# Linear attention ahead of two mixtures of experts: 64-token halves, x turned and gated in one product, and gated rows in memory

## What was changed

Attention works in two halves of 64 tokens within a tile, and each of its four kinds of product is made of 16 matmuls on 64x64 parts of the array, where there were 8 matmuls on larger parts or of 128 columns. The state is kept for each half, the product k times v of the next tile is made a tile ahead, and the mask needs 64 columns for each head. The four gate products, four transposes and one sum of a tile are replaced by four products with 144 columns, x against the identity with the gate weights beside it; ScalarE copies x and the gate parts out. The choice of the expert and the gate itself are worked out in rounds of three tiles during attention, x rows are multiplied by the gate on ScalarE before they are stored, and eight row buffers take the place of two. So no gate is gathered later, and the logits and slot weights have no gate factor. The q, k and v of a tile come in one transfer of 1 MB (8 KB in a row for each partition) through five buffers, where two of 512 KB went through three. The zero row of x is stored at the start. The loops over batches are unrolled.

```diff
...
-                if isinstance(i, int) and i == 0:
-                    sp.dma_start(const[:, 0:N_FIRST], const_h[:, 0:N_FIRST]).then_inc(s_const, 16)
-                    sp.dma_start(wg[:, :, :], wg_h).then_inc(s_wg, 16)
-                    sp.dma_start(const[:, N_FIRST:N_TURN], const_h[:, N_FIRST:N_TURN]).then_inc(s_turn, 16)
...
+            sp.dma_start(qkv[0][:, 2:4, :], qkv_h[0][:, 2:4, :]).then_inc(s_kv0, 16)
+            sp.dma_start(qkv[0][:, 0:2, :], qkv_h[0][:, 0:2, :]).then_inc(s_in[0], 16)
+            load_in(1)
+            sp.dma_start(yscale[:, :, :], yscale_h).then_inc(s_ysc, 16)
+            sp.dma_start(gw144[:, :, :], gw_h).then_inc(s_gw, 16)
+            for i in range(2, NB):
+                load_in(i)
+            sp.wait_ge(s_z, 1)
+            sp.dma_start(x_d[0:P, :], acc[:, :]).then_inc(s_x0, 16)
+            sp.dma_start(const[:, N_FIRST:N_TURN], const_h[:, N_FIRST:N_TURN]).then_inc(s_turn, 16)
             sp.dma_start(phi[:, :, :], phi_h).then_inc(s_phi, 16)
             sp.dma_start(const[:, N_TURN:], const_h[:, N_TURN:]).then_inc(s_rest, 16)
-
-            def load_round(r_):
-                for par in range(NB):
-                    sp.wait_ge(s_av, NB * r_ + par + 1)
-                    load(NB * r_ + par + NB, par)
             def load_w1(e_, p):
...
+                    decay_k(i + 2)
             def gather_x(i, s):
                 at = idx[0:SUB, cols(i, s)] if isinstance(i, int) else gidx[0:SUB, s:s + 1]
                 pool.sem_inc(s_alone_pool, 1)
                 pool.indirect_dma_start(xg[0:SUB, s, :], None, x_d, bass.IndirectOffsetOnAxis(ap=at, axis=0)).then_inc(s_xg[s], 16)
-
-            def gather_g(i, s):
-
-                at = idx[0:SUB, cols(i, s)] if isinstance(i, int) else gidx[0:SUB, s:s + 1]
-                pool.sem_inc(s_alone_pool, 1)
-                pool.indirect_dma_start(gx[0:SUB, s:s + 1], None, g_d, bass.IndirectOffsetOnAxis(ap=at, axis=0)).then_inc(s_gx, 16)
             def scatter_logits(i, s):
...
-                if i < MAIN:
-                    if i == 0:
-                        pool.wait_ge(s_gst, 16)
-                    else:
-                        pool.wait_ge(s_pT, i)
-                    for s in range(NS):
-                        gather_g(i, s)
             n = count_of(pool)
...
-                act.wait_ge(s_xst[par], 16 * n_stored)
+            def x_keep(i):
                 act.wait_ge(s_xt, i + 1)
-                act.activation(xrow[par][:, :], bank[5][:, :], ACT.Copy).then_inc(s_gev, 1)
-                act.wait_ge(s_gev, i + 2)
-                act.dma_start(x_d.rearrange("(i p) m -> i p m", p=P)[i], xrow[par][:, :]).then_inc(s_xst[par], 16)
-                act.wait_ge(s_gs, i + 1)
-                act.activation(lg[:, i:i + 1, :] if isinstance(i, int) else lg[:, bass.ds(i, 1), :],
-                               bank[6][:, 0:16].unsqueeze(1), ACT.Copy).then_inc(s_lg, 1)
-
-            with act.Fori(0, BATCH) as bt:
-                for c in range(CH):
-                    keep(bt * CH + c, c % 2, bt * (CH // 2) + c // 2 + 1)
-                    if c == 3:
-                        for p in range(NP):
-                            with act.If(bt == p):
-                                w1_high(0, p)
+                if i >= NX:
+                    act.wait_ge(s_xst[i % NX], 16 * (i // NX))
+                act.activation(xraw[i % NX][:, :].rearrange("p (b k d) -> p b k d", b=2, k=2),
+                               xbank[:, :, 0:2 * GW].rearrange("p b (k d) -> p b k d", d=GW)[:, :, :, 0:P], ACT.Copy).then_inc(s_xe, 1)
+                if i >= 2 * ROUND:
+                    act.wait_ge(s_pk, picked("lg", i // ROUND - 2))
+                act.activation(lgp[:, i % (2 * ROUND), :, :].rearrange("p (b k) d -> p b k d", b=2),
+                               xbank[:, :, 0:2 * GW].rearrange("p b (k d) -> p b k d", d=GW)[:, :, :, P:GW], ACT.Copy).then_inc(s_lg, 1)
+
+            def pick_exps(r_):
+                at = slice(ROUND * r_, ROUND * (r_ + 1))
+                act.wait_ge(s_pk, picked("lgs", r_))
+                act.activation(ex[:, at, :], lgs[:, at, :], ACT.Exp).then_inc(s_pe1, 1)
+                act.wait_ge(s_pk, picked("og", r_))
+                act.activation(eog[:, at], og[:, at], ACT.Exp, scale=-1.0).then_inc(s_pe2, 1)
+
+            def x_store(i):
+                act.wait_ge(s_pk, picked("g", i // ROUND))
+                act.wait_ge(s_xe, i + 1)
+                act.activation(xraw[i % NX][:, :], xraw[i % NX][:, :], ACT.Copy, scale=g[:, i:i + 1]).then_inc(s_gd, 1)
+                act.wait_ge(s_gd, i + 1)
+                act.dma_start(x_d.rearrange("(i p) m -> i p m", p=P)[i + 1], xraw[i % NX][:, :]).then_inc(s_xst[i % NX], 16)
+
+            for i in range(T):
+                if i - 2 * ROUND >= 0:
+                    x_store(i - 2 * ROUND)
+                if i % ROUND == 1 and i > ROUND:
+                    pick_exps(i // ROUND - 1)
+                x_keep(i)
+                if i in W1_TILES:
+                    w1_high(0, W1_TILES.index(i))
+            for i in range(T - 2 * ROUND, T - ROUND):
+                x_store(i)
+            pick_exps(T // ROUND - 1)
+            for i in range(T - ROUND, T):
+                x_store(i)
             act.activation(const16[:, 2 * P + T:], const[:, C_IOTA:C_IOTA + P], ACT.Copy)
             act.wait_ge(s_rest, 16)
             act.activation(const16[:, 0:2 * P + T], const[:, C_TRI:C_TRI + 2 * P + T], ACT.Copy).then_inc(s_c16, 1)
-            act.wait_ge(s_gt, T + 1)
-            act.activation(graw[:, :], bank[4][:, 0:P], ACT.Copy).then_inc(s_graw, 1)
...
                 dve.tensor_tensor(piece_of(w1_lo, p), piece_of(w1_raw, p), piece_of(w1_hi, p).bitcast(F32), ALU.subtract).then_inc(s_lo1, 1)
             dve.wait_ge(s_mask, 1)
...
-                        if c == 0:
-                            last = dve.tensor_copy(state[:, :, :], own)
-                        else:
-                            last = dve.tensor_tensor(state[:, :, :], own, sdec[:, :, :], ALU.add)
-                        last.then_inc(s_S, 1)
-                    if c == CH - 1:
-                        dve.wait_ge(s_hi1, bt + 1)
-                        at = bass.ds(bt * PIECE, PIECE)
-                        dve.tensor_tensor(w1_lo[:, at], w1_raw[:, at], w1_hi[:, at].bitcast(F32), ALU.subtract).then_inc(s_lo1, 1)
-                    if c == 0:
-                        dve.wait_ge(s_ysc, 16)
-                    dve.wait_ge(s_av, i + 1)
-                    by_bank = lambda t: t[:, :, :].rearrange("p (j b) t -> p j b t", b=2)
-                    dve.tensor_tensor(by_bank(xT), ybank[:, :, 0:2 * P].rearrange("p b (j t) -> p j b t", t=P), by_bank(yscale),
-                                      ALU.mult).then_inc(s_y, 1)
+            def state_second(i):
+                dve.wait_ge(s_kvd, i + 1)
+                own = sbank[:, 0, KV_AT].rearrange("p (a e) -> p a e", e=HD)
+                if i % CH > 0:
+                    dve.wait_ge(s_Sa, i // CH * (CH - 1) + i % CH)
+                    dve.tensor_tensor(st_b[i % 2][:, :, :], own, st_a[i % 3][:, :, :], ALU.add).then_inc(s_Sb, 1)
+                else:
+                    dve.tensor_copy(st_b[i % 2][:, :, :], own).then_inc(s_Sb, 1)
+
+            def state_first(i):
+                if i % CH > 0:
+                    dve.wait_ge(s_sd, i // CH * (CH - 1) + i % CH)
+                    dve.tensor_tensor(st_a[i % 3][:, :, :], sbank[:, 1, KV_AT].rearrange("p (a e) -> p a e", e=HD), sdec[:, :, :],
+                                      ALU.add).then_inc(s_Sa, 1)
+
+            def masked(i):
+                by_n = lambda t: t[:, :, :].rearrange("p (n a) t -> p n (a t)", n=2)
+                dve.wait_ge(s_sc, i + 1)
+                if i + 1 < T:
+                    dve.wait_ge(s_kvd, i + 2)
+                dve.tensor_tensor(by_n(am[i % 2]), sbank[:, :, 0:256], by_n(mask), ALU.mult).then_inc(s_m, 1)
+
+            def y_keep(i):
+                by_bank = lambda t: t[:, :, :].rearrange("p (j b) (x t) -> p (b x) j t", b=2, x=2)
+                dve.wait_ge(s_av, i + 1)
+                if i == 0:
+                    dve.wait_ge(s_ysc, 16)
+                dve.tensor_tensor(by_bank(xT[i % 2]), ybank[:, :, 0:P].rearrange("p b (j t) -> p b j t", t=HALF), by_bank(yscale), ALU.mult).then_inc(s_y, 1)
+
+            def pick(r_, part):
+                at = slice(ROUND * r_, ROUND * (r_ + 1))
+                TE3 = [P, ROUND, NE]
+                l_, o_ = lg[:, at, 0:NE], lg[:, at, NE:2 * NE]
+
+                def done(name, ins):
+                    ins.then_inc(s_pk, 1)
+
+                def after(name):
+                    dve.wait_ge(s_pk, picked(name, r_))
+
+                hot_ = hot[:, :, at].rearrange("p e j -> p j e")
+                if part == 0:
+                    dve.wait_ge(s_lg, ROUND * (r_ + 1))
```

(219 more changed lines are left out.)

222 lines of the change are left out of this document (81 added, 141 removed).

## The computation

```python
def _attn_ref(q, k, v):
    gamma = 1.0 - 2.0 ** (-5.0 - np.arange(H))
    for t in range(S):
        state = gamma[None, :, None, None] * state + np.einsum('bhd,bhe->bhde', k[:, :, t], v[:, :, t])
        y[:, :, t] = scale * np.einsum('bhd,bhde->bhe', q[:, :, t], state)
    return y

def _moe_ref(x, w_gate, w_output_gate, w1, w2):
    logits = x @ w_gate
    e_idx = np.argmax(logits, axis=1)
    probs = softmax(logits)
    gate_w = probs[np.arange(N), e_idx]
    eom = 1.0 / (1.0 + np.exp(-(x @ w_output_gate)))
    for e in range(E):
        mask = e_idx == e
        h = np.maximum(x[mask] @ w1[e], 0.0)
        ye = h @ w2[e]
        out[mask] = gate_w[mask, None] * eom[mask, e, None] * ye
    return out

def _moe2_ref(x, phi, w1, w2):
    logits = x @ phi
    d = softmax(logits, over tokens)
    slot_input = (d.T @ x).reshape(E, 4, D)
    slot_out[e] = np.maximum(slot_input[e] @ w1[e], 0.0) @ w2[e]
    c = softmax(logits, over slots)
    return c @ slot_out

def reference(q, k, v, ...):
    x = attention out as rows (B * S, H * D)
    return _moe2_ref(_moe_ref(x, ...), ...)
```

## The kernel as it stood

| | before |
|---|---|
| time, median of 3 runs | 524.14 us (519.78 to 532.36) |
| span of the profiled execution | 524.5 us |
| TensorE matmul busy | 465.7 us (89%) |
| TensorE weight load busy | 350.5 us (67%) |
| VectorE busy | 214.1 us (41%) |
| ScalarE busy | 164.1 us (31%) |
| GpSimd busy | 133.8 us (26%) |
| moved by DMA | 131.25 MB, mean 250 GB/s |

### Profiler output for the unedited kernel

One profiled execution on the slowest core, in us unless ns is written; L12 is line 12 of the kernel. 1 busy time (PEld: TensorE's weight loads), 2 busy tenths in 40 slices (PEclk: granted clock), 3 DMA queues, 4 the chain that ended last, 5 costly groups with the idle time before them and its releaser, 6 DMA issues.

```text
span 524.5 us, 10518 instructions
## 1 busy us (share of the span) xinstructions
PE 465.7 (89%) x4254; PEld 350.5 (67%) x4254; DVE 214.1 (41%) x385; ACT 164.1 (31%) x338; POOL 133.8 (26%) x143
## 2 busy tenths in 40 slices
PE   6989999978778989997997998997989999679991
PEld 5768888855465768875875876785777777323561
DVE  4545656558110133352442434533434343425342
ACT  2232322322221444333333424423423432201141
POOL 2303333301350033332432432333333042310000
PEclk9989999985878999999998999998999999879996
DMA  8979998996269931178086194392391474999988
GB/s 298 366 280 339 329 359 312 320 415 276 69 221 361 405 112 46 41 237 316 2 278 275 29 351 173 97 381 77 118 379 58 157 250 133 374 351 426 419 286 296
DMA packets 34210, 131.25 MB, mean 250 GB/s; under 512 B 5541, under 2 KB 12606, under 8 KB 29310
## 3 DMA queue, kind: packets, MB, share of 16 engines
q1 hardware_dynamic: 25374, 116.24, 59.5%
q0 software_dynamic: 5200, 7.95, 5.4%
q10 hardware_dynamic: 3600, 6.56, 3.3%
HBM read 117.41 MB, written 13.30 MB: 249 GB/s over the span
## 4 chain that ended last, share of the span: by engine, by line
PE 64%; DMA 23%; ACT 3%; issue 3%; DVE 3%; SPq 2%; POOL 0%; ACTq 0%; POOLq 0%; DVEq 0%
DMA w_raw<-in_w 19%; PE bank L1340 6%; PE bank L1341 5%; PE bank L1342 5%; PE bank L1264 4%; PE ybank L1292 4%; PE ybank L1427 4%; PE bank L1445 4%; PE bank L1306 3%; PE bank L1312 3%; PE bank L1570 3%; DMA x_rows<-xrow 2%; PE bank L1242 2%; PE bank L1285 2%; PE ybank L1275 2%
## 5 line engine op out<-in xcount | busy, mean ns | idle before, releaser
L1340 PE MATMUL bank<-xT_hi,w_hi 128*128 128x432 f32 x256 | 100.6, 393 | 10.9 <-ACT hT L710 9.4
L1341 PE MATMUL bank<-xT_lo,w_hi 128*128 128x432 f32 x256 | 94.1, 368 | 0.0
L1342 PE MATMUL bank<-xT_hi,w_lo 128*128 128x432 f32 x256 | 93.4, 365 | 0.0
L865 DVE TENSOR_TENSOR w_lo<-w_raw,w_hi 128x1024 fp32r<-128x1024 f32 x28 | 34.3, 1225 | 113.5 <-ACT w_hi L665 109.1
L1340 PEld LDWEIGHTS bank<-xT_hi,w_hi 128*128 128x128 f32 x256 | 49.8, 194 | 26.9 <-ACT hT L710 12.4
L710 ACT ACTIVATE hT<-bank 128x432 f32<-128x432 f32 x64 | 33.3, 526 | 78.6 <-PE bank L1342 74.7
L597 POOL DMA_INDIRECT slot_logits<-lcur,logit_row_of_row x32 | 32.7, 1021 | 86.2 <-DVE lcur L1014 78.9
L584 POOL DMA_INDIRECT xg<-x_rows,token_of_row x32 | 32.6, 1020 | 83.1 <-PE ybank L1355 59.9
L1342 PEld LDWEIGHTS bank<-xT_hi,w_lo 128*128 128x128 f32 x256 | 49.9, 195 | 2.7
L1341 PEld LDWEIGHTS bank<-xT_lo,w_hi 128*128 128x128 f32 x256 | 50.0, 195 | 1.7
L665 ACT ACTIVATE w_hi<-w_raw 128x1024 fp32r<-128x1024 f32 x32 | 33.7, 1054 | 51.3 <-DMA w_raw<-in_w 50.6
(11 more groups left out here) (190 smaller groups left out, 674.6 us busy)
## 6 DMA issues: line engine op xcount, KB each, us to landing
w_raw<-in_w SPq DMA_DIRECT2D x32, 512.0 KB, 5.4
units<-in_w2t SPq DMA_DIRECT2D x8, 2048.0 KB, 16.4
w<-in_w SPq DMA_DIRECT2D x8, 2048.0 KB
units<-in_v SPq DMA_DIRECT2D x14, 1024.0 KB, 13.3
qk<-in_qk SPq DMA_DIRECT2D x24, 512.0 KB, 5.5
kv<-in_kv SPq DMA_DIRECT2D x24, 512.0 KB, 6.5
units<-in_v SPq DMA_DIRECT2D x5, 2048.0 KB, 16.1
x_rows<-xrow ACTq DMA_DIRECT2D x25, 256.0 KB, 4.4
```

What stands on the lines that cost most here:

```text
L865: dve.tensor_tensor(piece_of(w1_lo, p), piece_of(w1_raw, p), piece_of(w1_hi, p).bitcast(F32), ALU.subtract).then_inc(s_lo1, 1)
L1340: pe.matmul(out, wh, xh, start=first_, stop=False)
L1341: pe.matmul(out, wh, xl, start=False, stop=False)
L1342: return pe.matmul(out, wl, xh, start=False, stop=last_)
```

## Measured

Change in run time: +4.9%.

The change made the kernel slower: 549.0 us (median of 4 runs, 548.2 to 549.8) against 527.4 us for the kernel before on the same chips. The ratio is 1.049, with a 95% interval of 1.042 to 1.056. The prediction was 502 us. A time of a version is the median of all its runs, while a ratio and its interval leave out a kernel's slow runs, over 1.5% above its fastest, so that the difference of two medians can be a few us off the ratios. The times further down were taken on several chips; each ratio is to the kernel before on the same chip.

A forecast was written before the change was run, and what follows sets the result against it. The prediction took TensorE to be busy without a gap in attention, with the DMA engines nearly full; behind it, TensorE's w2 products and their loads. 524 less 13.5 (attention) less 9 (behind it) gave about 502 us, range 489 to 516.

The forecast's parts named there:

- 3.85 was forecast: Attention: time per tile in us, taken from TensorE's 3.3 to 3.9, data movement's 3.3 to 3.7 and VectorE's 3.2.
- the saving of 13.5 us in attention: Attention: 24 tiles at 0.57 us less each, from better packing of the four attention products.
- 32 records: Attention on TensorE: each kind of product, 32 records of 64 columns on four parts, takes 0.5 to 0.7 us.
- the 144-column products: Attention on TensorE: four products replacing gates, transposes and sum take about 1.1 us per tile.
- VectorE's work: Attention: VectorE gets the small steps of the choice, about 3.2 us in all per tile.
- an outcome near the measured one, 543 us: Attention: small records go out no faster than today, tile 5.6 us, adding 28 us; chance of slower 0.06.
- 9 us less: Behind attention: zero row stored early and choice nearly made, against a 12.4 us store wait, save 9 us.
- the gathers of the gates: Main stage: gate gathers lie off the path, so dropping them gains nothing.

## Afterwards

### Why the prediction was wrong

**The main cause.** The change puts 136 TensorE records in a tile of 128 tokens where there were 78, and unrolls the loop over the 24 tiles; the code then doesn't arrive in time. The kernel before had a loop over the four batches and moved one packet of instructions between 20 and 106 us; the changed kernel moved 17, 0.28 MB, and TensorE stopped for up to 3.4 us in the middle of groups of products that have no wait in them. A tile took 5.35 us where 3.85 was forecast and 4.43 measured before. The decisive pair: two later versions of the changed kernel that differ only in whether TensorE's 24 tiles stand in a loop (with two idle products and the counts that go with it) took 524.5 and 538.2 us, ratios 0.996 and 1.025 to the kernel before: 13.7 us for code alone. In their profiled runs the last y came at 118.2 and 138.1 us. Unrolling the kernel before in the same way cost 1.1%.

The Trainium skill has this in the page "Runtime: NRT & Kernel Launch", section "Instruction fetch mechanics": the sequencer fetches code in blocks of 16 KiB on its own DMA queue while it executes, and crossing a block is mostly hidden. The block size agrees with the trace (0.28 MB in 17 packets, 16 KB each). "Mostly hidden" doesn't, where the DMA engines are 79% busy and 136 short records go by in a tile: the stops were 19.5 us of 80. With the loads of q, k and v cut to a few columns and the DMA engines 34% busy, the same code stopped for 5.5 us.

By the profiled runs the changed kernel needs 21.9 us more (546.4 against 524.5). Of these 6.0 are lost before the first copy of y, 21.2 in the 23 tiles from there to the last, 5.1 between the last y and the first main product, and 10.4 are gained behind it.

**The step that failed** was the saving of 13.5 us in attention, 24 tiles at 0.57 us less each. For one tile it compared what TensorE, VectorE and the DMA engines need and took 3.85 us, and each term was about right: 32 records took 0.47 us at best (0.5 to 0.7 forecast), the 144-column products 1.18 us (1.1), VectorE's work 3.3 us a tile (3.2). With the tiles in a loop and eleven row buffers, tiles from the seventh on took 3.7 us on average (3.3 to 3.9 forecast), with the DMA engines 95 to 100% busy at 352 to 404 GB/s. Two slips of the sum didn't matter: four kinds at 0.5 us and 1.1 us are 3.1 us, not 3.3, and 24 times 0.57 is 13.7. What the sum lacked was the unrolled loop, which stands plainly in the diff: a resource that no row of the kernel before showed, since its loop hardly used it. The forecast did name an outcome near the measured one, 543 us, but by another way, records that go out no faster than 34 ns each; they went out at 0.47 / 32 = 15 ns. Its nearness is luck.

**Behind attention** 9 us less were forecast, for a store wait of 12.4 us in the chain that was read as the last tile's own store. In the program the last tile's rows wait for a buffer whose earlier store, with real rows too, has to land; storing the row of zeros early doesn't touch that. On the kernel before, a row buffer of its own for the last tile, which takes that wait away, changed nothing (ratio 1.001, 0.997 to 1.006): the wait moved to the store of the tile before, beside the loads of turned w2. And the change put something new on this path: the scaled stores of the last six tiles on ScalarE, before the copies that TensorE's w2 products need. With these copies moved ahead, and the casts of the constants too, a version went from 537.5 to 528.2 us. So the term was wrong in sign: the gap from the last y to the first main product grew from 36.5 to 41.6 us.

**The start** wasn't looked at. The products made a tile ahead need the second tile's data before the first scores, so the first y came at 16.3 us and not at 10.3. This loss of 6 us is read from the traces; the one edit that was to give a part of it back, decaying the first state before the second tile's k, gave nothing.

**The order of the choice of experts** held up one tile in three by about 1 us, since y stood behind a step that waited for ScalarE. The prediction counted VectorE's time but not this wait. Moving the steps by a tile took 2.8 us off, within the uncertainty.

**What was right**: the gathers of the gates lay off the path. Without them the kernel before took 1.002 of its time (0.996 to 1.007). The 10.4 us that the changed kernel gained behind its first main product are therefore not theirs, and the prediction had nothing for them. About 5.6 of them lie in the first chunk and the rest mostly in the six after it. They don't come from the later start of the chunks either: in eleven profiled versions with the change the rest of the kernel took 364.1 to 368.8 us from the first main product on, whether that came at 148.4 us or at 186.9, and in the kernel before and three versions of it 372.7 to 375.9 us. What in the change brings them wasn't tested.

**Where the expected gain is.** The changed kernel with its side effects taken away (with the loop, the later choice, the decay of the first state moved, ScalarE's copies ahead of the stores, and eleven row buffers) took 515.4 us, 2.0% less than the kernel before (0.973 to 0.987). But that isn't the gain that was forecast: in the profiled runs the last y still comes at 114.1 us against 112.1 before, the gap behind it is 2.2 us shorter, and 10.9 us of the 11.1 stand behind the first main product. Attention gains about 9 us in the 18 later tiles (3.7 us each against 4.2) and loses more than that at the start, where the first y comes 5.7 us later and the next five tiles take 6.2 us each against 5.1 before. In this stretch TensorE's code is fetched for the first time, with "issue" waits of 9.7 us. Whether fewer instructions for each tile would bring them down wasn't tried.

### What to carry to other kernels

Count instructions as a stream with a rate of its own: before packing an array into smaller and shorter products, or unrolling a loop, look at how many packets the instruction queue moves in that stretch and how full the DMA engines are beside it. A stop in the middle of a group that has no wait is the mark of it. And a wait in the chain is a gain only when what stands behind it could have started: take it away alone, on the old kernel, before it is counted.

### What the runs showed of the hardware that was not expected

- A loop over six tiles of TensorE's code was fetched once: in the version with all 24 tiles in one loop the queue moved 6 packets up to 60 us and none from 60 to 120 us, although six tiles make some 6 x 136 records with as many weight loads. The Trainium skill says in "Runtime: NRT & Kernel Launch", section "Instruction fetch mechanics", that a taken branch out of the fetched window forces a fetch; neither this loop nor the shorter one of the kernel before, with one packet from 20 to 106 us, shows one at each pass.
- Four parts of the array do take records side by side. On 64x64 parts records of 64 columns started every 14 to 15 ns (32 took 0.47 us at best), where on two parts, before the change, records of 64 columns started every 31 ns. On the whole array a record of 144 columns started every 137 ns, from which 64 columns would take an estimated 61 ns. The Trainium skill says in "TensorEngine Tiling (Array Packing)", section "Key Properties", that such tiles load weights and multiply independently; the trace agrees.
- Instruction packets came late beside data in flight, and the size of the data's packets made no visible difference. With q, k and v cut to a few columns the "issue" waits fell from 19.5 to 5.5 us of 80 while a quarter more records got through. With the data ahead cut from six tiles to three in the first pass they fell from 10.3 to 0.6 us, though TensorE was also slower there, waiting for data. Cutting the data's packets from 8 to 4 KB did not help (558.4 us against 549.0).
